# First product of a block: the 64-row remainder of the contraction on the two halves of TensorE's rows, an even and an odd slot beside each other

**Trace summary.** One profiled execution on the slowest core, in us unless ns is written; L12 is line 12 of the kernel. 1 busy time (PEld: TensorE's weight loads), 2 busy tenths in 40 slices (PEclk: granted clock), 3 DMA queues, 4 the chain that ended last, 5 costly groups with the idle time before them and its releaser, 6 DMA issues.

```text
span 1242.4 us, 23150 instructions
## 1 busy us (share of the span) xinstructions
PE 1216.6 (98%) x8140; PEld 1181.0 (95%) x8140; DVE 797.8 (64%) x2194; ACT 657.3 (53%) x1735; POOL 423.7 (34%) x541
## 2 busy tenths in 40 slices
PE   6799999999999999999999999999999999999998
PEld 5799999999999999999999999999999999999998
DVE  5565565777665577655556777765556777766655
ACT  5455544444566666444545665644445556655554
POOL 0133342343343254332333245421212444433331
PEclk9899999999999999999999999999999999999999
DMA  8856432333445342223323322222222232222220
GB/s 292 260 177 190 151 123 72 96 113 123 144 146 163 125 134 80 75 78 125 120 79 123 97 93 88 92 72 74 77 78 87 74 107 93 92 95 87 73 77 34
DMA packets 85948, 139.16 MB, mean 112 GB/s; under 512 B 11256, under 2 KB 53859, under 8 KB 85788
## 3 DMA queue, kind: packets, MB, share of 16 engines
q1 hardware_dynamic: 78216, 118.67, 30.2%
q0 software_dynamic: 7616, 18.99, 4.7%
HBM read 81.37 MB, written 59.03 MB: 113 GB/s over the span
## 4 chain that ended last, share of the span: by engine, by line
PE 95%; DVE 2%; DMA 1%; POOL 1%; ACT 1%; issue 0%; SPq 0%; ACTq 0%; POOLq 0%
PE bank L809 21%; PE bank L810 9%; PE bank L790 8%; PE bank L797 7%; PE bank L798 7%; PE bank L794 7%; PE bank L791 7%; PE bank L869 5%; PE bank L813 4%; PE bank L905 4%; PE bank L843 2%; PE bank L928 2%; PE bank L812 2%; PE bank L889 2%; PE bank L926 1%; PE bank L851 1%
## 5 line engine op out<-in xcount | busy, mean ns | idle before, releaser
L1189 DVE SCALAR_TENSOR_TENSOR ht<-bank,ht 128x384 fp32r<-128x384 f32 x528 | 294.2, 557 | 369.3 <-ACT ht L1000 360.7
L1000 ACT ACTIVATE ht<-bank 128x384 fp32r<-128x384 f32 x528 | 259.8, 492 | 499.1 <-PE bank L798 497.5
L809 PE MATMUL bank<-w,ht 128*128 128x384 f32 x1320 | 420.8, 368 | 0.5 <-DVE ub L1197 0.2
L810 PE MATMUL bank<-w,ht 128*128 128x192 f32 x1320 | 330.9, 251 | 0.0
L1436 POOL TENSOR_TENSOR ub<-ub,tmp 128x576 f32<-128x576 f32 x87 | 124.6, 1433 | 451.1 <-DVE ub L1197 309.6
L809 PEld LDWEIGHTS bank<-w,ht 128*128 128x128 f32 x1320 | 248.8, 188 | 11.2 <-issue 10.4
L810 PEld LDWEIGHTS bank<-w,ht 128*128 128x128 f32 x1320 | 252.2, 191 | 0.0
L790 PE MATMUL bank<-uth,w1h 128*128 128x384 f32 x528 | 188.8, 358 | 0.1
L797 PE MATMUL bank<-uts,w1s 128*128 128x384 f32 x528 | 178.8, 339 | 0.6 <-DVE uts L1222 0.6
L794 PE MATMUL bank<-utl,w1h 128*128 128x384 f32 x528 | 178.6, 338 | 0.5 <-DVE utl L1214 0.5
L791 PE MATMUL bank<-uth,w1l 128*128 128x384 f32 x528 | 178.5, 338 | 0.0
(11 more groups left out here) (121 smaller groups left out, 2018.8 us busy)
## 6 DMA issues: line engine op xcount, KB each, us to landing
ub<-x_two SPq DMA_DIRECT2D x44, 288.0 KB, 3.0
mix<-mixed SPq DMA_DIRECT2D x44, 288.0 KB, 3.2
out<-ub SPq DMA_DIRECT2D x43, 288.0 KB
xin<-in_x SPq DMA_DIRECT2D x12, 864.0 KB, 7.1
x_conv<-xin SPq DMA_DIRECT2D x12, 756.0 KB
f1t<-f_copy SPq DMA_DIRECT2D x44, 198.0 KB, 2.5
vch<-v_split SPq DMA_DIRECT2D x42, 192.0 KB
mixed<-rowk SPq DMA_DIRECT2D x88, 74.2 KB
```

What stands on the lines that cost most here:

```text
L809: e.matmul(dn[t][:, 0:2 * D], hh, w2[ph][:, m, :], start=(m == 0), stop=False)
L810: mm = e.matmul(dn[t][:, 0:D], hl, w2[ph][:, m, 0:D], start=False, stop=False)
L1000: e.activation(hth[q % 4], up[q % 3][:, 0:TOK], ACT.Relu).then_inc(act_h, 1)
L1189: e.scalar_tensor_tensor(htl[q % 4], up[q % 3][:, 0:TOK], 0.0, hth[q % 4].bitcast(F32), ALU.max, ALU.subtract).then_inc(dve_l, 1)
```

**Timings so far.**

- median of 3 runs: 1244.59 us (1242.63 to 1245.35)
- span of the profiled execution: 1242.4 us
- TensorE matmul (PE): busy 1216.6 us, 98%, 8140 instructions
- TensorE weight load (PEld): busy 1181.0 us, 95%
- VectorE (DVE): busy 797.8 us, 64%
- ScalarE (ACT): busy 657.3 us, 53%
- GpSimd (POOL): busy 423.7 us, 34%
- chain of work that ended last: PE 95%, DVE 2%, DMA 1%, POOL 1%, ACT 1%

**Reference program.**

```python
# _attn_ref: a causal 7-tap convolution per head over the sequence
# _moe_ref
h = xt @ U @ V                              # xt = x.transpose(0, 2, 1), rank 32
u = x + h.transpose(0, 2, 1)
ch = np.maximum(u @ w_ch1, 0.0) @ w_ch2     # w_ch1 192 x 768, w_ch2 768 x 192
return u + ch
# _moe2_ref
mixed = np.real(np.fft.fft(np.fft.fft(x, axis=1), axis=2))
u = x + mixed
un = (u - mu) / np.sqrt(var + 1e-06)        # mean and variance over the channels
ch = np.maximum(un @ w_ch1, 0.0) @ w_ch2
return u + ch
```

**Patch.** A slot now has four products over 128 rows: `w1h x uth`, `w1l x uth`, `w1t x uth2` and `w1h x utl`. `uth2` holds the high part of the last 64 channels twice, once on each half of the partitions, and `w1t` holds the high weights on its first half and the low weights on its second. What is left, high weights x low values of the last 64 channels, contracts over 64 rows: the even slot uses partitions 0 to 63 and is ended at the start of the odd slot, which begins with the same product on partitions 64 to 127, in another bank. ScalarE's `hidden` and VectorE's `lows` of two slots are done behind each other in odd slots. In phase 1 the transposes of the last 64 channels are three instead of two (the 64 channels are written twice by `centre_rest`), and in phase 0 ScalarE and VectorE write `uth2` and `utl2` in two instructions instead of one.

```diff
--- before.py
+++ after.py
@@ -785,17 +783,26 @@
                 ph, par, q = phase(n), n % 2, n * M6 + m
                 wait(e, dve_l, q - 2)
                 o, c = up[q % 3][:, 0:TOK], slice(m * 128, (m + 1) * 128)
+                first = m % 2 == 0
+                if not first:
+                    before = up[(q - 1) % 3][:, 0:TOK]
+                    e.matmul(before, w1s[ph][0:64, (m - 1) * 128:m * 128], utl2[0:64, par], start=False, stop=True)\
+                        .then_inc(pe_up, 1)
+                    e.matmul(o, w1s[ph][64:128, c], utl2[64:128, par], start=True, stop=False)
                 if m == 0:
                     copied(e, ("turn", n, 0))
-                e.matmul(o, w1h[ph][:, c], uth[:, par], start=True, stop=False)
+                e.matmul(o, w1h[ph][:, c], uth[:, par], start=first, stop=False)
                 e.matmul(o, w1l[ph][:, c], uth[:, par], start=False, stop=False)
                 if m == 0:
+                    copied(e, ("turn", n, 1))
+                e.matmul(o, w1t[ph][:, c], uth2[:, par], start=False, stop=False)
+                if m == 0:
                     taken(e, ("turn", n, 0))
-                e.matmul(o, w1h[ph][:, c], utl[:, par], start=False, stop=False)
+                mm = e.matmul(o, w1h[ph][:, c], utl[:, par], start=False, stop=not first)
                 if m == 0:
                     taken(e, ("turn", n, 1))
-                e.matmul(o, w1s[ph][:, c], uts[:, par], start=False, stop=False)
-                e.matmul(o, w1t[ph][:, c], uts[:, par], start=False, stop=True).then_inc(pe_up, 1)
+                if not first:
+                    mm.then_inc(pe_up, 1)
 
             def down_slot(n, m):
                 ph, q = phase(n), n * M6 + m
...
@@ -851,9 +860,10 @@
                     mm = e.transpose(o[:, t * 128:(t + 1) * 128], un_first[:, t, :], ident[:])
                 mm.then_inc(pe_tb[q], 1)
                 o, q = empty(e, ("turn", n, 1))
-                e.wait_ge(act_un, (k + 1) * TB * 2)
-                e.transpose(o[:, 0:128], un_rest[:, 0:128], ident[:])
-                e.transpose(o[0:64, 128:256], un_rest[:, 128:192], ident[:]).then_inc(pe_tb[q], 1)
+                for t in range(TB):
+                    e.wait_ge(act_un, k * TB * 2 + TB + t + 1)
+                    mm = e.transpose(o[:, t * 128:(t + 1) * 128], un_rest[:, t, :], ident[:])
+                mm.then_inc(pe_tb[q], 1)
 
             def dft128(w):
                 k = dft_order.index(w)
...
@@ -1017,10 +1028,10 @@
                 copy(uth[:, par], o[:, 0:TOK]).then_inc(act_tb[q], 1)
                 o, q = full(e, ("turn", n, 1))
                 if phase(n) == 0:
-                    copy(uts[0:64, par], o[0:64, 0:TOK]).then_inc(act_tb[q], 1)
-                else:
-                    copy(outer_tiles(uts, par, 0), o[0:64, 0:256].rearrange("p (t q) -> p t q", t=2))
-                    copy(uts[64:128, par, 128:256], o[64:128, 0:128]).then_inc(act_tb[q], 1)
+                    copy(uth2[0:64, par], o[0:64, 0:TOK])
+                    copy(uth2[64:128, par], o[0:64, 0:TOK]).then_inc(act_tb[q], 1)
+                else:
+                    copy(uth2[:, par], o[:, 0:TOK]).then_inc(act_tb[q], 1)
 
             def spectrum_high(n):
                 if n == 0:
...
@@ -1045,7 +1056,8 @@
 
             def centre_rest(n):
                 for t in range(TB):
-                    e.activation(un_rest[:, t * 64:(t + 1) * 64], u_slot(n)[:, t, 128:D], ACT.Identity,
+                    rest = u_slot(n)[:, t, 128:D].unsqueeze(1).broadcast_to([128, 2, 64])
+                    e.activation(un_rest[:, t, :].rearrange("p (k c) -> p k c", k=2), rest, ACT.Identity,
                                  bias=nm[:, n % 2, t:t + 1]).then_inc(act_un, 1)
 
             def group_high(b, g):
...
@@ -1111,7 +1123,9 @@
                     e.wait_ge(ld_w1[n], 48)
                     copy(w1h[n][:], w1l_raw[n][:]).then_inc(w_h[n], 1)
                 elif part == 1:
-                    copy(w1s[n][:], w1t_raw[n][:]).then_inc(w_h[n], 1)
+                    copy(w1s[n][:], w1t_raw[n][:]).then_inc(w_both[n], 1)
+                    e.wait_ge(w_both[n], 1)
+                    copy(w1t[n][0:64], w1t_raw[n][0:64]).then_inc(w_h[n], 1)
                 else:
                     e.wait_ge(ld_w2[n], 16)
                     copy(w2[n][:, :, 0:D], w2_raw[n][:, :, D:2 * D]).then_inc(w_h[n], 1)
...
@@ -1149,10 +1163,12 @@
                 for m in range(M6):
                     if m == 0 and pv is not None:
                         partial(pv)
-                    if m + 2 < M6:
+                    if m % 2 == 1 and m + 2 < M6:
+                        hidden(n, m + 1)
                         hidden(n, m + 2)
-                    elif nx is not None:
-                        hidden(nx, m + 2 - M6)
+                    elif m % 2 == 1 and nx is not None:
+                        hidden(nx, 0)
+                        hidden(nx, 1)
                     for kind, b, g, q in groups.get((n, m), ()):
                         if kind == "in":
                             group_high(b, g)
...
@@ -1214,13 +1230,11 @@
                 e.tensor_tensor(utl[:, par], o[:, 0:TOK], uth[:, par].bitcast(F32), ALU.subtract).then_inc(tb_free[q], 1)
                 o, q = copied(e, ("turn", n, 1))
                 if phase(n) == 0:
-                    e.tensor_tensor(uts[64:128, par], o[0:64, 0:TOK], uts[0:64, par].bitcast(F32), ALU.subtract)\
+                    e.tensor_tensor(utl2[0:64, par], o[0:64, 0:TOK], uth2[0:64, par].bitcast(F32), ALU.subtract)
+                    e.tensor_tensor(utl2[64:128, par], o[0:64, 0:TOK], uth2[0:64, par].bitcast(F32), ALU.subtract)\
                         .then_inc(tb_free[q], 1)
                 else:
-                    e.tensor_tensor(outer_tiles(uts, par, 64), o[0:64, 0:256].rearrange("p (t q) -> p t q", t=2),
-                                    outer_tiles(uts, par, 0).bitcast(F32), ALU.subtract)
-                    e.tensor_tensor(uts[0:64, par, 128:256], o[64:128, 0:128], uts[64:128, par, 128:256].bitcast(F32),
-                                    ALU.subtract).then_inc(tb_free[q], 1)
+                    e.tensor_tensor(utl2[:, par], o[:, 0:TOK], uth2[:, par].bitcast(F32), ALU.subtract).then_inc(tb_free[q], 1)
 
             def fold_sum(n):
 
...
@@ -1387,10 +1401,12 @@
                 for m in range(M6):
                     if m == 0 and pv is not None:
                         add_residual(pv)
-                    if m + 2 < M6:
+                    if m % 2 == 1 and m + 2 < M6:
+                        lows(n, m + 1)
                         lows(n, m + 2)
-                    elif nx is not None:
-                        lows(nx, m + 2 - M6)
+                    elif m % 2 == 1 and nx is not None:
+                        lows(nx, 0)
+                        lows(nx, 1)
                     if m == 0 and nx is not None:
                         if phase(nx) == 0:
                             make_u(nx)
...
@@ -1420,6 +1436,10 @@
                         t_low(t_last[(n, m)])
                     if m == 4 and n in (1, 2):
                         v_low(n + 1)
+                    if (n, m) == (8, 4):
+                        e.wait_ge(w_h[1], 2)
+                        e.tensor_tensor(w1t[1][64:128], w1t_raw[1][64:128], w1s[1][64:128].bitcast(F32), ALU.subtract)\
+                            .then_inc(w_both[1], 1)
             for t in range(TB):
                 e.wait_ge(act_p2, LAST * TB + t + 1)
                 u = u_slot(LAST)[:, t, :]
```

More of the change, by code:

```diff
@@ L203, in program @@
         utl = sb("utl", [128, 2, TOK], F32R)
-        uts = sb("uts", [128, 2, TOK], F32R)
+        uth2 = sb("uth2", [128, 2, TOK], F32R)
+        utl2 = sb("utl2", [128, 2, TOK], F32R)
         xf = sb("xf", [128, 2, TB, D], F32)
@@ L210, in program @@
         un_first = sb("un_first", [128, TB, 128], F32)
-        un_rest = sb("un_rest", [128, TB * 64], F32)
+        un_rest = sb("un_rest", [128, TB, 128], F32)
         mix = sb("mix", [128, TB, D], F32)
@@ L438, in program @@
         ld_w2 = [sem(f"ld_w2_{n}") for n in range(2)]
+        w_both = [sem(f"w_both{n}") for n in range(2)]
         w_h, w_l = (w0_h, w1_h), (w0_l, w1_l)
@@ L539, in spectrum_parts @@
             return [tiles[:, 0], tiles[:, 1:TB]]
-        def outer_tiles(t, par, p0):
-            return t[p0:p0 + 64, par].rearrange("p (t q) -> p t q", t=TB)[:, 0::2, :]
         block_ctx = ctx.enter_context(nc.Block())
@@ L838, in turn @@
                 taken(e, ("low", n, 1))
[L839 to L844, removed]
+                o, q = empty(e, ("turn", n, 0))
+                for t in range(TB):
+                    mm = e.transpose(o[:, t * 128:(t + 1) * 128], u_slot(n)[:, t, 0:128], ident[:])
+                mm.then_inc(pe_tb[q], 1)
+                o, q = empty(e, ("turn", n, 1))
+                for t in range(TB):
+                    mm = e.transpose(o[0:64, t * 128:(t + 1) * 128], u_slot(n)[:, t, 128:D], ident[:])
```

(8 more changed lines are left out.)

**Effect.** New time over old: 1.047, so slower.

The changed kernel takes 1302.63 us (median of 4 runs, 1301.57 to 1303.55) against 1244.0 us for the kernel before in the same comparison: ratio 1.047, 95% interval 1.0455 to 1.0485. The forecast was 1214 us, in a range of 1201 to 1270 us.

A forecast was written before the change was run, and what follows sets the result against it. The prediction took TensorE, 98% busy, to bound the kernel. From 1244.6 us it took 37 us for overlapped pairs and added 7 us for extra work, about 1214 us, in a range of 1201 to 1270 us.

The forecast's parts named there:

- TensorE bounds the kernel: Whole kernel: TensorE is 98% busy and the chain runs over it for 95% of the span.
- At most 0.18 us goes in each of 264 pairs: Fifth products of even and odd slots stream together on different row halves, saving one 0.18 us step: at most 47 us.
- sum with full overlap: Forecast time if both products of every pair stream at the same time: 1206 us.
- Two loads one behind the other: Ahead of a pair, both weight loads in sequence take 0.22 us, not 0.18; gain 0.14 us a pair, 37 us.
- 7 us are added by transposes, weights and waits: Added work: 44 transposes of 0.11 us, 5 us, and some 2 us of longer weight preparation and waits.
- A change of tile shape costs nothing: On TensorE, nine products on 64 columns took 0.175 us each, with no gap at either end.
- The strongest other way: TensorE empties around each pair: bare weights cost 0.36 us against 0.18 saved, about 1299 us; chance of slower 0.28.

**Why the prediction was wrong.**

The main cause of the loss: every change of TensorE between products over all 128 rows and 64-row products costs time, and no weights are loaded ahead across it. One way in and one way out together cost 0.361 us. Two kernels that differ only in whether their two extra products run over 128 or 64 rows (both on the same half) took 1251.8 and 1347.2 us: 95.4 us for 264 pairs, a pair being the 64-row product of an even slot and that of the odd slot behind it. The overlap that the change buys with it is worth 0.169 us a pair, 44.6 us, which is what putting both products on the same half added to the 1302.6 us of the changed kernel.

With 8.5 us for the new order, copies and transposes the loss is 8.5 + 95.4 - 44.6 = 59.3 us. These three terms are differences of successive kernels and add up by construction (the medians of the kernel before, 1244.0 and 1243.3 us in the two comparisons, account for the 0.7 us over the measured 58.6). Two other runs test them. With the two products of each pair apart they give 1347.2 + 95.4 = 1442.6 us, and it took 1440.5; with the three pairs of a block in one run they give 1302.6 less two thirds of 95.4, 1239.0 us, and it took 1242.3.

That the engine really empties at a change is inferred from the late starts and the late loads, since the ends of products are modelled in the trace.

Point by point:

- TensorE bounds the kernel, and time taken from it is time gained: right. It held 95% of the chain before and 97% after, and with the new relu order, but all rows, the kernel took only 8.5 us more than before.
- At most 0.18 us goes in each of 264 pairs, 47 us: right in mechanism and size. The two products start 3 to 4 ns apart in all 264 pairs, and the overlap is worth 0.169 us. (The forecast's sum with full overlap, 1244.6 - 47 + 7, is 1205 us, not 1206.)
- Two loads one behind the other leave only 0.14 us a pair: wrong, on the careful side. The loads of the two halves also start together. With one of the two products left out the kernel took 1300.9 us, within 2 us of the changed kernel, so the second cost next to nothing.
- 7 us are added by transposes, weights and waits: close; with both products over all rows the kernel took 8.5 us more than before. 4.8 us of that are the 44 transposes; the rest was not resolved.
- A change of tile shape costs nothing, since nine products on 64 columns had no gap at either end: this step failed, and the sum of the forecast held no term for it. It was the answer for 64 columns in fp32r products of 384 columns and was carried over to rows. Columns are free there: with two 64-column products in place of the pair the kernel took 1250.5 us. Rows are not: 64 rows cost 0.36 us a pair, while 96 rows took 1251.7 us, the same as 128.
- The strongest other way, bare weights on the way in and out at 0.18 us each and 1299 us in all, is what happened. Its price came from the 59 bare loads in the trace of the kernel before (10.4 us), and it was 3.6 us from the measured time; in the changed kernel the bare weight queue was 42.3 us ahead of the pairs and 49.9 us behind them, 0.16 and 0.19 us each. A slower kernel was given a chance of 0.28 when the trace held a case for it: 43 of those 59 bare loads stood right behind Fourier products on 64 columns. The forecast had looked at the case without a gap and left the case with one unexplained. With those Fourier products widened to 128 columns the kernel before took 1228.1 us instead of 1243.1.

The Trainium skill, TensorEngine Tiling (Array Packing), Key Properties, says that changing the tiling mode drains the engine. For row halves the runs agree as far as they can show it: a change costs time and bares the weight loads, 0.36 us for one way in and out. The Trainium skill, TensorE: Matmul & The Clock Gate, Part 3, says that products on different row groups start within about 4 ns of each other; the trace agrees, with 3 to 4 ns in each of the 264 pairs.

How many pairs stand in one run decides. A block had three pairs and six changes. With all three pairs together, and so two changes a block, the kernel took 1242.3 us against 1302.6, on the same number of 64-row products (it adds them to the wrong slots' sums); with the two products of each pair apart, and so twelve changes, 1440.5 us. Pairs can pay only where a change of rows serves several of them, and with three PSUM banks for the open sums of six slots this kernel, as it is laid out, cannot put them together.

**What to carry to other kernels.**

Before two 64-row products are set beside each other, count the borders to full-row products: one way in and out cost 0.36 us here, and an overlapped pair of 384 columns gave back 0.17 us, so at least three pairs in a run are wanted for a gain (an estimate from these two numbers; three in a run took 1242.3 us where all rows took 1251.8). In a TensorE that reads 98% busy, look for weight loads that start only together with their own product ("issue" idle of the weight queue), since matmul records hide that time. Where a plain fp32 product fills only 64 columns between full ones and the trace shows a late start and a bare weight load at its borders, widen it with columns that nobody reads: for 44 groups of six Fourier products this took the kernel from 1243.1 to 1228.1 us.

**What the runs showed of the hardware that was not expected.**

- Into and out of half the rows: 0.361 us in sum for two products on one half, 0.34 us with three pairs between (60.3 us for 176), 0.35 us with one product (137.9 us less 44.6 for the lost overlap, for 264). 96 rows instead of 64 cost nothing (1251.7 us against 1251.8 with 128).
- Half the columns: no cost for fp32r products of 384 columns (1250.5 us against 1251.8 with full shapes), but 0.34 us for each run of six plain fp32 products of 132 columns (15.0 us for 44 runs).
- Weight loads of the two row halves run at the same time: they start 3 to 4 ns apart in all 264 pairs and take 0.18 us each, where two full loads of the same stretch start at least 0.10 us apart.
- A 64-row product that stands alone costs about 0.52 us (137.9 us for 264 of them moved away from their partner), nearly three times the 0.18 us of a full product with all 128 rows.
